# A sequence transform folded into quarter and half frequencies, its rows laid out by class

## The diff under test

The even rows are parted once more, into rows 4m and rows 4m + 2 (three chunks each). Both need only a quarter of the frequencies (313 columns), and their sum and difference give the even rows' part over half of them. The odd rows keep five chunks over 625 frequencies, in two pieces of 313 and 312 columns. Rows are laid out by class on the host (row_order), so a load takes whole classes: first the six chunks of even rows, then the five of odd rows. A unit is now either both even classes (6 products) or the odd rows' two pieces (10 products), and each table comes in three pieces, the first cosine piece between the loads of x. ScalarE copies only one product of each pair of units; VectorE makes plus and minus, and joins them with the odd rows' products in four operations.

```diff
@@ -33,12 +33,16 @@
 CAP = N // E
 HALF = S // 2
 QH = HALF // 2
-NC = QH // P + 1
-KH = QH + 1
-KCUT = KH // 2 + 1
-SPANS = ((0, KCUT), (KCUT, KH))
-PARTS = ((0, 3), (3, NC))
+QUARTER = QH // 2
+KQ = QUARTER + 1
+KREST = QH + 1 - KQ
+EC = QUARTER // P + 1
+OC = -(-QH // P)
+PARTS = ((0, 2 * EC), (2 * EC, 2 * EC + OC))
+NC = PARTS[1][1]
+PIECE_AT = (0, 2 * EC * KQ, (2 * EC + OC) * KQ, (2 * EC + OC) * KQ + OC * KREST)
 NU = 4 * B + 2
+PAD = 160
 NB = B * HALF // P
 NT1 = 2 * NB
 TPE = -(-CAP // P)
@@ -127,14 +131,24 @@
 NCONST = _at
 
 
+def row_order():
+
+    m = np.arange(P)[:, None]
+    evens = [4 * (c * P + m) + r for r in (0, 2) for c in range(EC)]
+    return np.concatenate(evens + [2 * (c * P + m) + 1 for c in range(OC)], 1)
+
+
 def constants():
 
-    n = 2 * np.arange(NC * P)[None, :] + np.arange(2)[:, None]
-    ang = 2 * np.pi * ((n[:, :, None] * np.arange(KH)) % S) / S
+    n = row_order()
+    ang = 2 * np.pi * ((n[:, :, None] * np.arange(QH + 1)) % S) / S
     keep = (n <= HALF)[:, :, None]
     edge = np.where((n == 0) | (n == HALF), 0.5, 1.0)[:, :, None]
-    lay = lambda t: np.ascontiguousarray(
-        t.reshape(2, NC, P, KH).transpose(2, 0, 1, 3)).astype(np.float32)
+
+    def lay(t):
+        pieces = (t[:, 0:2 * EC, 0:KQ], t[:, 2 * EC:, 0:KQ], t[:, 2 * EC:, KQ:])
+        return np.concatenate([p.reshape(P, -1) for p in pieces], 1).astype(np.float32)
+
     cos_n, sin_n = lay(np.cos(ang) * keep * edge), lay(np.sin(ang) * keep)
     c = np.zeros((P, NCONST), np.float32)
 
...
@@ -216,17 +231,19 @@
             v = arena[:, spot[name][0]:spot[name][1]]
             return v.rearrange(pattern, **kw) if pattern else v
 
-        cosb = fft("cos", "p (q c k) -> p q c k", q=2, c=NC)
-        sinb = fft("sin", "p (q c k) -> p q c k", q=2, c=NC)
-        even = fft("even", "p (b q c d) -> p b q c d", b=B, q=2, c=NC)
-        odd = fft("odd", "p (b q c d) -> p b q c d", b=B, q=2, c=NC)
-        mid_col = fft("mid_col", "p (q c b) -> p q c b", q=2, c=NC)
+        def trig(name):
+            t = fft(name)
+            return [t[:, PIECE_AT[i]:PIECE_AT[i + 1]].rearrange("p (c k) -> p c k", k=KREST if i == 2 else KQ) for i in range(3)]
+
+        cosb, sinb = trig("cos"), trig("sin")
+        even = fft("even", "p (b c d) -> p b c d", b=B, c=NC)
+        odd = fft("odd", "p (b c d) -> p b c d", b=B, c=NC)
+        mid_col = fft("mid_col", "p (c b) -> p c b", c=NC)
         seqA, seqB = fft("seqA"), fft("seqB")
-        xlow = fft("xlow", "p (u c q d) -> p u c q d", u=2, c=CP, q=2)
-        xmir = fft("xmir", "p (u c q d) -> p u c q d", u=2, c=CP, q=2)
-        fsum = fft("sum", "p (c q d) -> p q c d", c=CP, q=2)
-        fdif = fft("dif", "p (c q d) -> p q c d", c=CP, q=2)
-        half = fft("half", "p (u k) -> p u k", u=3)
+        xlow = fft("xlow", "p (u c d) -> p u c d", u=2, c=CP)
+        xmir = fft("xmir", "p (u c d) -> p u c d", u=2, c=CP)
+        fsum, fdif = fft("sum", "p (c d) -> p c d", c=CP), fft("dif", "p (c d) -> p c d", c=CP)
+        quarter, plus, minus = (fft(n, "p (u k) -> p u k", u=2) for n in ("quarter", "plus", "minus"))
         NST = 6
         s0 = spot["xlow"][0]
         store = arena[:, s0:s0 + NST * 2 * D].rearrange("p (u h d) -> p u h d", u=NST, h=2)
...
@@ -530,18 +550,15 @@
                     sp.wait_ge(s_g2, n - 1)
                 u = n % 2
                 c0, c1 = PARTS[h]
-                rows = slice(c0 * 2 * P, c1 * 2 * P)
-                sp.dma_start(xlow[:, u, 0:c1 - c0],
-                             x[b, rows].rearrange("(c p q) d -> p c q d", p=P, q=2)).then_inc(s_low[u], 16)
-                sp.dma_start(xmir[:, u, 0:c1 - c0],
-                             x_rev[b, rows].rearrange("(c p q) d -> p c q d", p=P, q=2)).then_inc(s_mir[u], 16)
+                sp.dma_start(xlow[:, u, 0:c1 - c0], x[b, :, c0:c1]).then_inc(s_low[u], 16)
+                sp.dma_start(xmir[:, u, 0:c1 - c0], x_rev[b, :, c0:c1]).then_inc(s_mir[u], 16)
+                if n == 0:
+                    sp.dma_start(cosb[0], table_piece(cos_n, 0)).then_inc(s_cos[0], 16)
                 if n == 1:
-                    for h, (k0, k1) in enumerate(SPANS):
-                        for q in range(2):
-                            sp.dma_start(cosb[:, q, :, k0:k1], cos_n[:, q, :, k0:k1]).then_inc(s_cos[h], 16)
-                    for h, (k0, k1) in enumerate(SPANS):
-                        for q in range(2):
-                            sp.dma_start(sinb[:, q, :, k0:k1], sin_n[:, q, :, k0:k1]).then_inc(s_sin[h], 16)
+                    for i in (1, 2):
+                        sp.dma_start(cosb[i], table_piece(cos_n, i)).then_inc(s_cos[i], 16)
+                    for i in range(3):
+                        sp.dma_start(sinb[i], table_piece(sin_n, i)).then_inc(s_sin[i], 16)
                 if n == 3:
                     sp.dma_start(cst[:], const).then_inc(s_const, 16)
                     sp.dma_start(wgate[:], wg1.rearrange("(c p) e -> p c e", p=P)).then_inc(s_gw, 16)
@@ -643,13 +660,13 @@
                     pool.wait_ge(s_even, n + 2)
                 if n:
                     pool.wait_ge(s_odd, n)
-                pool.tensor_tensor(fdif[:, :, 0:w].rearrange("p q c d -> p c q d"), xlow[:, u, 0:w], xmir[:, u, 0:w],
+                pool.tensor_tensor(fdif[:, 0:w], xlow[:, u, 0:w], xmir[:, u, 0:w],
                                    ALU.subtract).then_inc(s_g2, 1)
                 pool.wait_ge(s_g2, n + 1)
                 if n == 0:
-                    pool.memset(odd[:, :, :, :, 0], 0.0)
-                o = odd[:, b, :, c0:c1]
-                pool.tensor_tensor(o[:, :, :, 1:P], fdif[:, :, 0:w, 1:P], fdif[:, :, 0:w, D - 1:P:-1],
+                    pool.memset(odd[:, :, :, 0], 0.0)
+                o = odd[:, b, c0:c1]
+                pool.tensor_tensor(o[:, :, 1:P], fdif[:, 0:w, 1:P], fdif[:, 0:w, D - 1:P:-1],
                                    ALU.subtract).then_inc(s_odd, 1)
 
 
@@ -871,29 +888,29 @@
                 mm.then_inc(s_rt_ps, 1)
 
             for n, (b, q, h) in enumerate(work_list):
-                k0, k1 = SPANS[h]
-                w = k1 - k0
-                if q == 0 and h == 0:
-                    pe.wait_ge(s_even, 2 * (b + 1))
-                    pe.wait_ge(s_edge, 2 * (b + 1))
-                if q == 1 and h == 0:
-                    pe.wait_ge(s_odd, 2 * (b + 1))
+                if q == 0:
+                    pe.wait_ge(s_even, 2 * b + h + 1)
+                    pe.wait_ge(s_edge, 2 * b + h + 1)
+                if q == 1:
+                    pe.wait_ge(s_odd, 2 * b + h + 1)
                 if q == 2 and h == 0:
                     pe.wait_ge(s_even, 2 * B)
                     pe.wait_ge(s_edge, 2 * B)
-                if b == 0 and q < 2:
-                    pe.wait_ge((s_cos, s_sin)[q][h], 32)
                 if n == NU - 4:
                     gates_of_features()
                 if n >= 3:
                     pe.wait_ge(s_seq, n - 2)
                 m = B if q == 2 else P
+                t = (cosb, sinb, cosb)[q]
                 for r in range(2):
-                    for c in range(NC):
-                        a = (even[:, b, r, c, :], odd[:, b, r, c, :], mid_col[:, r, c, :])[q]
-                        t = (cosb, sinb, cosb)[q]
-                        mm = pe.matmul(bank[2 * (n % 3) + r][0:m, 0:w], a, t[:, r, c, k0:k1],
-                                       start=(c == 0), stop=(c == NC - 1))
+                    piece, chunks_ = ((0, range(r * EC, (r + 1) * EC)), (1 + r, range(2 * EC, NC)))[h]
+                    if b == 0 and q < 2 and not (h == 0 and r):
+                        pe.wait_ge((s_cos, s_sin)[q][piece], 16)
+                    w = KREST if piece == 2 else KQ
+                    for c in chunks_:
+                        a = (even[:, b, c, :], odd[:, b, c, :], mid_col[:, c, :])[q]
+                        mm = pe.matmul(bank[2 * (n % 3) + r][0:m, 0:w], a, t[piece][:, c if h == 0 else c - 2 * EC, :],
+                                       start=(c == chunks_[0]), stop=(c == chunks_[-1]))
                     mm.then_inc(s_half_ps if r == 0 else s_other_ps, 1)
 
 
...
@@ -1245,19 +1262,19 @@
                 b, h = loads[n]
                 c0, c1 = PARTS[h]
                 act.wait_ge(s_sum, n + 1)
-                act.copy(even[:, b, :, c0:c1, 0], fsum[:, :, 0:c1 - c0, 0])
-                act.copy(mid_col[:, :, c0:c1, b], fsum[:, :, 0:c1 - c0, P]).then_inc(s_edge, 1)
+                act.copy(even[:, b, c0:c1, 0], fsum[:, 0:c1 - c0, 0])
+                act.copy(mid_col[:, c0:c1, b], fsum[:, 0:c1 - c0, P]).then_inc(s_edge, 1)
 
             for n in range(2):
                 edges(n)
             for n, (b, q, h) in enumerate(work_list):
 
-                w = SPANS[h][1] - SPANS[h][0]
-                m = B if q == 2 else P
-                act.wait_ge(s_half_ps, n + 1)
-                if n >= 3:
-                    act.wait_ge(s_seq, n - 2)
```

(76 more changed lines are left out.)

## What the kernel has to compute

```python
def _attn_ref(x):
    X = np.fft.fft(x, axis=1)
    X = np.fft.fft(X, axis=2)
    return X.real.astype(np.float32)

def reference(**kwargs):
    ...
    attn_out = _attn_ref(**attn_kwargs)
    x = attn_out.reshape(B * S, D)               # 9984 rows of 256
    x = _moe_ref(x=x, **moe_kwargs)              # 8 experts, filled up to N // E rows each
    return _moe2_ref(x=x, **moe2_kwargs)         # 8 experts, each row to its best one
```

## Baseline

| what | us |
|---|---|
| median of 3 runs | 1402.94 (1402.28 to 1404.41) |
| the profiled execution | 1403.07 |
| its span in the profile | 1401.3 |
| TensorE matmuls busy | 1293.0 (92%) |
| VectorE busy | 750.0 (54%) |
| GpSimd busy | 561.6 (40%) |
| ScalarE busy | 329.3 (23%) |
| matmuls of the sequence transform, line 895, busy | 98.3 |

### Profiler output for the unedited kernel

The page is one execution under the profiler, slowest core; times in us unless marked ns, Lnnn a source line. Parts: engine busy times, 40 slices in busy tenths (PEclk is TensorE's granted clock), DMA queues, the critical chain, the costliest instruction groups (busy, mean ns, idle before and its releaser), DMA issues.

```text
span 1401.3 us, 31585 instructions
## 1 busy us (share of the span) xinstructions
PE 1293.0 (92%) x10842; PEld 1195.6 (85%) x10843; DVE 750.0 (54%) x1978; ACT 329.3 (23%) x796; POOL 561.6 (40%) x548
## 2 busy tenths in 40 slices
PE   5999899829999999999999996999999999999996
PEld 4757788717988898888999986999999999999996
DVE  2733788885657568876554454433443344333442
ACT  0103110022322223232333331222222222222221
POOL 2800002314456374747556553331444142444411
PEclk9999755558999999999999998899999999999998
DMA  9605441011212122222232212221223122232110
GB/s 344 230 4 181 174 152 62 32 51 48 91 39 68 61 68 71 69 69 70 70 98 79 77 56 77 70 75 45 68 73 105 41 72 72 75 103 72 45 42 20
DMA packets 70735, 116.25 MB, mean 83 GB/s; under 512 B 7785, under 2 KB 50546, under 8 KB 70641
## 3 DMA queue, kind: packets, MB, share of 16 engines
q1 hardware_dynamic: 46864, 72.36, 15.4%
q0 software_dynamic: 11808, 31.03, 6.7%
q10 hardware_dynamic: 11968, 11.63, 3.0%
HBM read 81.83 MB, written 34.45 MB: 83 GB/s over the span
## 4 chain that ended last, share of the span: by engine, by line
PE 75%; DVE 9%; issue 2%; DMA 1%; ACT 1%; POOL 0%; ACTq 0%; POOLq 0%; DVEq 0%; SPq 0%
PE bank L1053 22%; PE bank L1055 21%; PE bank L1054 21%; PE bank L963 4%; PE bank L946 2%; DVE hot_r L1681 2%; PE bank L1192 1%; PE bank L1065 1%; DVE hot_q L1682 1%; DVE hot_q L1680 1%; DVE arena L1571 1%; DMA arena<-spectrum,idxe 0%; DVE hT_low L1848 0%; DVE xT_low L1841 0%; DVE arena L1565 0%
## 5 line engine op out<-in xcount | busy, mean ns | idle before, releaser
L1053 PE MATMUL bank<-weights_high,hT_high 128*128 (+1 forms) x1328 | 388.4, 292 | 0.0
L1055 PE MATMUL bank<-weights_high,hT_low 128*128 (+1 forms) x1328 | 378.3, 285 | 0.0
L1054 PE MATMUL bank<-weights_low,hT_high 128*128 (+1 forms) x1328 | 377.0, 284 | 0.0
L1053 PE MATMUL bank<-xT_high,weights_high 128*128 128x256 f32 (+1 forms) x1072 | 337.7, 315 | 7.5 <-DVE xT_low L1841 4.1
L1055 PE MATMUL bank<-xT_high,weights_low 128*128 128x256 f32 (+1 forms) x1072 | 333.9, 311 | 0.0
L1054 PE MATMUL bank<-xT_low,weights_high 128*128 128x256 f32 (+1 forms) x1072 | 333.4, 311 | 0.0
L1054 PEld LDWEIGHTS bank<-weights_low,hT_high 128*128 128x128 f32 x1328 | 250.5, 189 | 0.0
L1053 PEld LDWEIGHTS bank<-weights_high,hT_high 128*128 128x128 f32 x1328 | 250.2, 188 | 0.1
L1055 PEld LDWEIGHTS bank<-weights_high,hT_low 128*128 128x128 f32 x1328 | 250.2, 188 | 0.0
L1053 PEld LDWEIGHTS bank<-xT_high,weights_high 128*128 128x128 f32 x1072 | 206.0, 192 | 21.6 <-DVE xT_low L1841 4.9
L1055 PEld LDWEIGHTS bank<-xT_high,weights_low 128*128 128x128 f32 x1072 | 204.9, 191 | 11.8
(11 more groups left out here) (249 smaller groups left out, 1459.4 us busy)
## 6 DMA issues: line engine op xcount, KB each, us to landing
arena<-middle ACTq DMA_DIRECT2D x44, 258.0 KB
spectrum<-arena SPq DMA_DIRECT2D x39, 256.0 KB, 2.2
arena<-in_w2a_t SPq DMA_DIRECT2D x8, 1024.0 KB, 4.9
raw<-in_w1a SPq DMA_DIRECT2D x8, 1024.0 KB
raw<-in_w2a SPq DMA_DIRECT2D x8, 1024.0 KB
raw<-in_w1b SPq DMA_DIRECT2D x8, 1024.0 KB
raw<-in_w2b SPq DMA_DIRECT2D x8, 1024.0 KB
arena<-in_x SPq DMA_DIRECT2D x4, 768.0 KB, 4.8
```

The source lines that it names most:

```text
L1053: pe.matmul(out_, a[0], b[0], start=start, stop=False)
L1054: pe.matmul(out_, a[0], b[1], start=False, stop=False)
L1055: return pe.matmul(out_, a[1], b[0], start=False, stop=stop)
```

## On the chip

The kernel now needs 0.75% less time.

The changed kernel took 1391.88 us (median of 4 runs, 1390.67 to 1394.99), the kernel before 1402.61 us (median of 4, 1401.39 to 1404.41): a ratio of 0.9925, 95% interval 0.9912 to 0.9937, 10.7 us less. The profiled execution took 1394.99 us, the slowest of the four, with a span of 1393.2 us, so it stands nearer to the kernel before than the medians do; what is read from it here is the sequence transform.

A forecast was written before the change was run, and what follows sets the result against it. TensorE was taken as the limit in the sequence transform: minus 19.7 us of products, minus 4.4 us of start, plus 10 us of waits, so some 14 us earlier, 1389 us, range 1385 to 1397.

The forecast's parts named there:

- The work removed: Sequence transform on TensorE: 144 products instead of 180, 36 x 0.55 = 19.7 us of work gone.
- The start: First product of the sequence transform at about 10.5 us, 4.4 us earlier, needing about 2.5 MB loaded instead of 4.2 MB.
- The third and fifth loads: Input to VectorE's folds: third load's data near 30 us; TensorE waits for the join behind the fifth load's fold.
- The waits: TensorE inside the sequence transform: 10 us of waits before 55 us, none after.
- The sum: Sequence transform: minus 19.7, minus 4.4, plus 10, so it ends some 14 us earlier, near 100 us.
- the added operations of the joins: VectorE: joins go from 4 or 5 to 6 or 7 operations of 0.48 us a transform, hidden behind 8.8 us of products.
- A fold that is late holds the joins behind it: VectorE works in order, so folds waiting for data hold up the joins that free PSUM; TensorE then waits.
- The clock as the way to the other side: Gaps halve TensorE's clock during the transform: stage ends 25 us later than forecast, 1414 us; chance of slower 0.04.
- everything behind the stage shifts unchanged: All work behind the sequence transform moves earlier with the stage's end, some 14 us, giving 1389 us.

## Afterwards

### Why the prediction was right on the time and short on the waits

The main cause of the measured 10.7 us: the sequence transform is TensorE's stage, and 144 products in place of 180 take 19 us of work out of it, but VectorE's folds and joins, fed by late data and slowed by GpSimd, cannot follow at that pace. With four products of each pair of classes made twice, so 180 again and all else of the change in place, the kernel took 1397.04 us and the stage ended at 108.84 us with no wait inside. With 144 it took 1391.88 us and ended at 103.28 us. So 19 us of work are worth 5.6 us of time. The other 5 us of the gain over the kernel before (stage end 113.90 us) come at 180 products from the start, at 9.88 us instead of 14.91, which waits for the first load's fold and not for the cosine table behind two loads; at 144 products the two gains overlap.

- The work removed: forecast 19.7 us from 36 products of 0.55 us. Nearly right: in stretches without a wait a product took 0.53 us in both kernels, which makes 19 us. The 0.55 us were an average over the whole stage and took in the gate products (0.9 us) and its start at half the pace, 6.1 us long in the kernel before.
- The start: forecast at 10.5 us instead of 14.9 us, 4.4 us gained. It came at 9.8 us, 5.1 us earlier. As a term of its own it is not on the path: with the first unit held back to 14.97 us the stage ended at 102.65 us and the kernel took 1390.01 us, no later than with the early start. The sum takes the start as a gain and the waits as a loss, and the two are largely the same time: a later start shortens the wait ahead of the eighth unit by as much.
- The third and fifth loads: data near 30 us was forecast for the third load, and it came at 26.2 us. The fifth load's came at 44.4 us, 47.8 us in the kernel before; that TensorE would wait for the join behind its fold was right.
- The waits: forecast 10 us before 55 us and none after. Before 55 us TensorE waited 1.2 us for the odd fold and 8.7 us for the join behind the fifth fold, as forecast in kind and size. None after is what failed: 1.7 us came at 71.4 us.
- The sum: it makes the stage 89.3 us long from its first product (10.5 to 99.8 us); it lasted 93.5 us (9.8 to 103.3). Of the 4.2 us, 1.7 us are the wait at 71.4 us, 1.2 us the products at a granted clock of 0.50 behind the long wait, and 0.6 us the price of a product; 1.5 us came back because the start at half the pace was 3.3 us long and not 6.1; the rest, some 2 us, lies in gaps of a few tenths, the second unit's input at 14.9 us among them (estimates from the rows). So the forecast is 3.5 us too hopeful of 14, and its range holds the result.
- Why a wait comes behind 55 us: the forecast priced VectorE's folds as if alone and called the added operations of the joins hidden. Beside GpSimd's the folds were up to four times as long (0.95 us became 4.05 us), and VectorE had no idle time from 44.4 to 77.8 us. With GpSimd's last four folds cut to one chunk of 128 rows each, their other values left out, the stage ended at 98.53 us with no wait behind the eighth unit: 4.8 us earlier, of which 1.6 us are data that came earlier. The kernel before has the same slow folds (4.07 us), under products long enough to cover them. The joins' added operations lie in the full stretch as well, some 3 us of it; no run took them out.
- A fold that is late holds the joins behind it: forecast, and right, but the order alone is not the cause. With that fold moved behind the join the wait of 8.7 us went, and 1.9, 2.2 and 3.4 us of new waits came; the stage ended at 102.83 us. With only the casts and copies of the feature tables moved out of VectorE's full stretch it ended at 100.38 us; with both moved it ended at 97.61 us, 1386.19 us for the kernel.
- The clock as the way to the other side: forecast as a threat of 25 us. It fell to half in the long wait, as feared, but rose again within 3 us of work, which cost 1.2 us. The threat's own terms do not give 25 us: half of 79 us of products at double time adds 39.5 us.
- That everything behind the stage shifts unchanged: the medians moved by 10.7 us and the stage's end by 10.6. The two profiled executions differ by 8.1 us only, as the part behind the stage took 2.5 us longer in the one of the changed kernel; it differs by as much between other executions, so the runs bear the step out to some 3 us.

What stays open: why the fifth load comes as late as 42 to 44 us. In the trace its buffer is free only when GpSimd's subtraction for the third load is done, at 36.5 us, and that waits for VectorE's fourth fold. Letting GpSimd begin earlier, or a third buffer, was not tried. It is open as well how much of the earlier start and of the earlier data comes from the order of the loads and how much from the layout by class, as no run changed one alone.

### What to carry to other kernels

Work taken from the engine that bounds a stage is worth its time only until the next engine in line has no slack left: read that engine's timeline over the stretch, sum its busy time at the lengths it has there, and not at those it has alone. When one change brings both an earlier start and shorter work, ask which later event would hold the engine in any case; gains ahead of it do not add. Moving one operation within a full in-order queue brought at most 0.5 us here; moving work out of the full stretch as well brought 5.7 us, about 1 us of it by earlier data. And where the first instructions of a stage are longer than the rest, take the price of one from the steady part.

### What the runs showed of the hardware

- VectorE operations with both operands in SBUF and GpSimd's took turns by whole instructions: 128x762 float32 in 0.95 us alone and 4.05 us beside GpSimd, a 128x128 cast in 0.22 and 2.91 us, GpSimd's 128x1536 subtraction in 3.43 and 4.99 us. VectorE operations with one operand in PSUM took 0.47 us throughout.
- TensorE stood still for 8.7 us and worked at a granted clock of 0.50 (1.2 GHz) for the next 3 us or so; then it was back at 1.00 (2.4 GHz). At 0.50 an instruction of 313 columns took 728 ns at the median, at 1.00 it took 426 ns. At the start of the stage, where the clock column reads 1.00, it took 728 ns as well, for 6.1 us before the change and 3.3 us after.
- The DMA queue moved 415 GB/s on average from 5 to 27 us after the change, where rows of x lie contiguous for each partition, and 368 before; in the first 60 us it used 1167 packets under 2 KB instead of 6305. With that and smaller tables ahead of it the third load's data came at 26.2 us instead of 32.2 us. The layout was not tried by itself.
